# Expert trips of an attention, routed-expert and MLP kernel: the first output group goes ahead of the third first-layer group

### What does this kernel compute?

```python
def _moe_ref(x, w_gate, w1, w2):            # x: (3072, 512), w1: (8, 512, 1024), w2: (8, 1024, 512)
    logits = x @ w_gate
    ...                                     # tokens to experts in order of logit, 384 for each
    for e in range(E):
        mask = assigned == e
        h = np.maximum(x[mask] @ w1[e], 0.0)
        out[mask] = h @ w2[e]
    return out

def _moe2_ref(x, w_in, w_out, alpha):       # w_in: (512, 2048), w_out: (2048, 512)
    h = x @ w_in
    g = np.maximum(h, 0.0) + alpha * np.minimum(h, 0.0)
    return g @ w_out
```

### What does the change do?

In ORDER the output group ("a", 0) moves from behind ("h", 2) to between ("h", 1) and ("h", 2); the list begins h0, h1, a0, h2, h3, a1, h4 where it began h0, h1, h2, a0, h3, a1, h4. The search's first sum is made behind a0 and its second behind h2, in place of behind h2 and behind a0. TensorE, ScalarE and VectorE follow the new list. Before a0's entry ScalarE makes the high part of the third w2 piece, as `if what == "a" and 1 < s + LAG < FC` says; this conversion therefore comes ahead of ScalarE's work for h2.

```diff
             ORDER = []
             for s in range(SLOTS):
                 ORDER.append(("h", s))
-                if s % FC >= LAG or s >= FC + LAG:
+                if s == 1:
+                    ORDER.append(("a", 0))
+                elif s != LAG and (s % FC >= LAG or s >= FC + LAG):
                     ORDER.append(("a", s - LAG))
                 if s in (FC - 1, SLOTS - 1):
                     ORDER += [("a", s - n) for n in range(LAG - 1, -1, -1)]
...
-            SUMMED = [("h", 2), ("a", 0), ("h", 4), ("a", 2), ("h", 6), ("a", 4), ("a", 6), ("h", 8), ("h", 11), ("a", 9), ("h", 13), ("a", 11),
+            SUMMED = [("a", 0), ("h", 2), ("h", 4), ("a", 2), ("h", 6), ("a", 4), ("a", 6), ("h", 8), ("h", 11), ("a", 9), ("h", 13), ("a", 11),
                       ("h", 15), ("h", 17), ("h", 18)]
```

### What does the profiler show before the change?

One profiled execution on the slowest core, in us unless ns is written; L12 is line 12 of the kernel. 1 busy time (PEld: TensorE's weight loads), 2 busy tenths in 40 slices (PEclk: granted clock), 3 DMA queues, 4 the chain that ended last, 5 costly groups with the idle time before them and its releaser, 6 DMA issues.

```text
span 1162.3 us, 22884 instructions
## 1 busy us (share of the span) xinstructions
PE 1095.6 (94%) x7861; PEld 979.6 (84%) x7861; DVE 580.3 (50%) x1842; ACT 471.0 (41%) x1137; POOL 439.2 (38%) x422
## 2 busy tenths in 40 slices
PE   5999999339999999999999999999999999999997
PEld 4888888229988988898889888988898899898986
DVE  6877876554452445254434543553445245524452
ACT  4777777013334333433433343324332433343333
POOL 3777200024225423442453245225521562255224
PEclk9999999659999999999999999999999999999999
DMA  5888653023012302220121113011301130123011
GB/s 130 206 221 224 152 140 95 21 82 92 1 39 72 90 0 63 75 60 25 48 81 45 36 45 99 18 36 45 106 11 36 45 113 4 36 63 99 0 46 62
DMA packets 135614, 83.20 MB, mean 72 GB/s; under 512 B 83920, under 2 KB 118736, under 8 KB 135568
## 3 DMA queue, kind: packets, MB, share of 16 engines
q1 hardware_dynamic: 128928, 60.86, 19.2%
q0 software_dynamic: 6640, 21.76, 6.1%
HBM read 70.02 MB, written 12.58 MB: 71 GB/s over the span
## 4 chain that ended last, share of the span: by engine, by line
PE 73%; issue 3%; POOL 2%; DVE 2%; ACT 0%; POOLq 0%; DVEq 0%
PE b_bank L1252 24%; PE b_bank L1254 22%; PE b_bank L1253 22%; PE b_bank L1232 3%; POOL w_lo L868 1%; POOL out_dram L908 1%; PE b_bank L1247 1%; PE b_bank L1221 1%; PE b_bank L1234 0%; PE b_bank L1208 0%; ACT x_gathered L967 0%; DVE onehot L1028 0%; DVE onehot L1052 0%; POOL w_lo L872 0%; POOL x_gathered L878 0%
## 5 line engine op out<-in xcount | busy, mean ns | idle before, releaser
L900 POOL TENSOR_TENSOR hT_lo<-g,hT_hi 128x384 fp32r<-128x384 f32 x128 | 129.6, 1012 | 376.3 <-ACT hT_hi L955 376.2
L1252 PE MATMUL b_bank<-yT_hi,wi_hi 128*128 128x384 f32 x512 | 176.0, 344 | 0.0
L1254 PE MATMUL b_bank<-yT_hi,wi_lo 128*128 128x384 f32 x512 | 172.4, 337 | 0.0
L1253 PE MATMUL b_bank<-yT_lo,wi_hi 128*128 128x384 f32 x512 | 171.6, 335 | 0.0
L1189 DVE SCALAR_TENSOR_TENSOR g<-neg,minus_slope,g 128x384 f32<-128x384 f32 x128 | 86.5, 675 | 146.0 <-ACT neg L952 145.0
L1252 PE MATMUL b_bank<-wo_hi,hT_hi 128*128 128x512 f32 x384 | 154.5, 402 | 0.0
L1253 PE MATMUL b_bank<-wo_lo,hT_hi 128*128 128x512 f32 x384 | 151.3, 394 | 0.0
L1254 PE MATMUL b_bank<-wo_hi,hT_lo 128*128 128x512 f32 x384 | 151.2, 394 | 0.0
L955 ACT ACTIVATE hT_hi<-g 128x384 fp32r<-128x384 f32 x128 | 67.2, 525 | 179.1 <-DVE g L1189 179.1
L951 ACT ACTIVATE g<-b_bank 128x384 f32<-128x384 f32 x128 | 62.8, 491 | 150.4 <-PE b_bank L1254 143.3
L868 POOL TENSOR_TENSOR w_lo<-w_stage,w_hi 128x512 fp32r<-128x512 f32 x66 | 88.6, 1342 | 88.3 <-ACT w_hi L916 88.1
(11 more groups left out here) (176 smaller groups left out, 2030.8 us busy)
## 6 DMA issues: line engine op xcount, KB each, us to landing
w_stage<-in_moe_w_dram SPq DMA_DIRECT2D x134, 256.0 KB, 2.8
arena<-in_q_dram SPq DMA_DIRECT2D x24, 256.0 KB, 3.2
arena<-in_k_dram SPq DMA_DIRECT2D x24, 256.0 KB, 3.8
arena<-in_v_dram SPq DMA_DIRECT2D x24, 256.0 KB, 4.2
x_rows<-arena SPq DMA_DIRECT2D x24, 256.0 KB, 2.8
stage<-in_moe_w_in_dram POOLq DMA_DIRECT2D x16, 256.0 KB, 4.6
stage<-in_moe_w_out_dram POOLq DMA_DIRECT2D x16, 256.0 KB, 3.8
arena<-in_v_dram SPq DMA_DIRECT2D x16, 32.0 KB, 2.6
```

Source lines behind the costliest of these rows:

```text
L900: pool.tensor_tensor(hT[1][:, s % 3, :], g32[:, s % 2, :], hT[0][:, s % 3, :].bitcast(F32), ALU.subtract).then_inc(t_gr, 1)
L1252: pe.matmul(dst, stat[0], mov[0], start=first, stop=False)
L1253: pe.matmul(dst, stat[0], mov[1], start=False, stop=False)
L1254: return pe.matmul(dst, stat[1], mov[0], start=False, stop=last_)
```

### How fast was the old version?

| | before |
|---|---|
| median of 3 runs | 1163.47 us (1163.32 to 1163.64) |
| profiled execution, time / span | 1164.22 us / 1162.3 us |
| TensorE matmuls busy | 1095.6 us (94%) |
| VectorE busy | 580.3 us (50%) |
| ScalarE busy | 471.0 us (41%) |
| GpSimd busy | 439.2 us (38%) |
| TensorE's share of the chain that ended last | 73% |
| mean granted TensorE clock | 0.977 |

### What happened to the run time?

New time over old: 1.0137, so slower.

The kernel after takes 1179.62 us (median of 4 runs, 1178.07 to 1181.20) against 1163.39 us before: a ratio of 1.0137, 95% interval 1.0125 to 1.0150. It is 16 us slower. The profiled execution took 1178.35 us with a span of 1176.4 us, 14.1 us above that of before.

A forecast was written before the change was run, and what follows sets the result against it. The prediction took TensorE to bound the expert trips: 9 us gained from the filled hole, less 4.5 (3 for late h4, 1.5 for the search's third operand), gives 4.5 us saved and 1159.0 us, range 1155.8 to 1162.2.

The forecast's parts named there:

- The hole between h1 and h2: Between h1 and h2 TensorE waits for the third w1 piece's low part; a0's matmuls fill it, saving 9 us.
- ScalarE held up by the w2 piece: Third w2 piece's conversion, ahead of h2's activation, waits for its DMA; h4 starts 0 to 0.8 us late, 3 us together.
- The length of the search's chain beside GpSimd's splits: Search's third operand slips behind h2's low part and meets GpSimd's splits before the third sum; 1.5 us lost.
- its way to the other side: GpSimd's splits precede the comparison every trip; late h4 and third sum exceed the hole: about 1165; over 0.2% slower: 0.08.

### Why was the prediction wrong?

The main cause: in seven of the eight trips the comparison that VectorE makes for the search for the next expert was ready 1.7 us after TensorE needed it for the third sum. That is 12.0 us of waiting, and behind some of these waits TensorE ran at half clock. The comparison was late because its chain began late and took 5.5 us in place of 3.0; with only one of the two, the third sum hardly waited. With the comparison made earlier and nothing else changed, the kernel took 1159.17 us in place of 1179.62.

- **The hole between h1 and h2, in which TensorE waited for a split of GpSimd, 9 us to win: right.** With ScalarE put back on the old list, and TensorE and VectorE on the new one, the kernel took 1154.42 us against 1164.12 before: 9.7 us.
- **ScalarE held up by the w2 piece, and h4 late by 0 to 0.8 us a trip, 3 us together: right.** The kernel after lists 3.0 us in six waits of at most 0.6 us for GpSimd's split. ScalarE stood idle for 5.94 us in the seventh trip. That this one conversion's place is the root was shown both ways: ScalarE alone on the new list made the kernel before slower, 1173.39 us.
- **The length of the search's chain beside GpSimd's splits: the step that failed.** The prediction saw that the third operand would start late and meet the splits. It gave it "about half a microsecond of room before the third sum" and put 1.5 us on it, for all eight trips together. The room was about right: in the seventh trip the chain began at 952.32, and with its old 3.0 us it would have ended 0.8 us before TensorE was free. The length was wrong: the chain took 5.5 us in every trip, 2.5 us more, and so the operand was 1.7 us late in seven of them. GpSimd made three splits without a gap, and VectorE lost to each: key 0.64 us for 0.16, threshold 1.24 for 0.25, comparison 2.75 for 1.74. With GpSimd's second split held back until the operand was made, threshold and comparison took 0.26 and 1.74 us, and the kernel 1160.21 us. The kernel with ScalarE on the old list shows the other half: its chain took 4.4 to 5.6 us as well, but began 2.4 us earlier in the trip and was in time. The trace of before held the sizes: a key of 1.14 us, a threshold of 1.39 and, in other visits, comparisons of 2.47. With these the chain comes to an estimated 5.8 us. The Trainium skill, "SBUF — State Buffer", section "Who interferes with whom", has VectorE instructions with two SBUF inputs contend with GpSimd instructions that read SBUF; it calls the shared port pair an exclusive lock and says that the order of issue decides who blocks. The trace agrees: the key, a tensor_tensor issued at 953.07 into a split that ran from 952.41 to 953.70, ended at 953.71.
- **The clock: not in the sum at all.** In the profiled execution the second trip took 2.9 us and the seventh 1.4 us more than the 113.1 us of undisturbed ones, each with a stretch at a lower granted clock. Some 5 us of the 14.1 us by which the spans differ stand in such trips, the eighth with its 1 us included; most of the rest is 1.2 us in each of seven trips, the waits less the filled hole. What the prediction did have was the direction of the danger: its way to the other side, 1165 us, named GpSimd's splits ahead of the comparison and h4's lateness. It was given too small a price and too small a chance.
- **Sum.** Without the third operand's wait the kernel, with the comparison moved ahead, took 1159.17 us against 1164.12 before, 5.0 us faster. The forecast's other two terms, 9 less 3, give 6. That the time itself lies so near the 1159.0 us forecast is luck, since that number held 1.5 us for the operand.

### What carries over to other kernels?

Where several engines walk one list in order, moving an entry moves every engine's work for that entry. Look up, for each engine, what stands behind the moved item and how long its own input keeps it back; here TensorE was right to go early, and ScalarE should have kept the old list (1154.42 us in place of 1179.62). Look also at how much room is left: there the comparison of the seventh trip was ready just as TensorE came.

When an engine that was held up goes on, its followers can run as a burst: GpSimd made its three splits without a gap when ScalarE had waited 5.94 us for a DMA, and also, with ScalarE on the old list, when it had waited 4.06 us for TensorE. Durations read from a trace in which they were spread out do not hold for instructions of VectorE that fall into a burst of GpSimd; take the longest ones that the trace shows beside such work, for every instruction of the chain.

### What did the runs show of the hardware that was not expected?

In the seventh trip of the kernel after, a TensorE that had stood still for 1.7 us, after a wait of 0.5 us that had ended 2.4 us earlier, was seen at 0.50 of its clock for 3.2 us about 2 us later, though it was busy again by then. It did not follow every time: the third to sixth trips have nearly the same waits and a granted clock of 1.00 throughout. What decides between the two was not tried.

VectorE can lose to several GpSimd instructions in a row: a threshold of 0.25 us took 1.24, and the comparison behind it lost about another microsecond (2.75 us for 1.74) to the split that began 0.13 us before it. GpSimd loses in the same way, its next split taking 2.76 us in place of 1.29 behind that comparison (956.14 in the seventh trip); before, one that began 0.09 us behind the comparison took 2.80.
